# Attention feeding two MoE layers on one core: another order of the first nine units' turns, more load buffers, and low parts of w_out made by VectorE

## The chip, the cores and the metric

One Trainium2 chip, one of its cores. The metric is the device time of one execution in microseconds; lower is better.

## The reference, cut to what matters

Inputs are q, k, v of shape (4, 8, 576, 64) and four weights, w_in and w_out of each of two layers. All is float32. The weights are (512, 2048) and (2048, 512).

```python
q_d, k_d, v_d = (a.reshape(B, H, 144, 4, D).mean(axis=3) for a in (q, k, v))
out_up = np.repeat(sm_attn(q_d, k_d, v_d), 4, axis=2)       # softmax attention of the pooled rows
scores = np.where(abs(i - j) < 4, q @ k.T / 8, -1e9)
out_local = softmax(scores) @ v
x = (out_up + out_local), as (2304 tokens, 512)
x = (h - tanh(h)) @ w_out     with h = x @ w_in
out = (h * cos(h)) @ w2_out   with h = x @ w2_in
```

## The kernel before, in words

**Attention** is done in 36 units (`UNITS`, lines 41 to 45), nine for each of the four batches: a *local* unit is 116 queries of all eight heads against 64 keys for each half of them, a *pooled* unit is 72 pooled queries of four heads against 144 pooled keys. The first nine (0 to 8, `FIRST = 8`) are local 0 to 3, pooled 4 to 7, local 8. A unit passes through these steps, and the name of each is that of a function:

- `scores(u)` on TensorE (L405, L411; pooled L421) into a pair of PSUM banks. For u up to 8 the pair is `u % 4`, so scores(u) wait until gather(u - 4) has emptied it. One or more matmuls on a tile of zeros (`keep_warm`, L388, here called fills) go before.
- `top_score` (L724) and `maximum` (L730) on VectorE, `exponentials` on ScalarE (L589, eight activations for a local unit, four for a pooled one), then `guard` (L737), `invert` (L743) and `normalise` (L749) on VectorE.
- `transposes` on TensorE (L430, L436), `evacuate` on ScalarE (L599), `mixes` on TensorE (L452, L460), `gather` on VectorE (L770 to L790), which writes or adds into x.

The pooled sums of batch 0 are made by VectorE for k (`pool_k`, L797, L799, from kf) and by POOL for q (from qf) and v (v4_0, 72 rows of 8 KB; `sum_of_four`, L944, L947): first the four pairs of q, then eight sums of v, four for each half of the heads. Semaphore `pooled` counts them; mixes of pooled units 4 and 5 need the first four of v, units 6 and 7 all eight. Those of batches 1 to 3 are made by POOL from chunks (`chunk`, sixteen for a batch, two buffers; SP issues a load when the chunk two before has been summed).

**The layers.** x is split into xh and xl (`split_x`, L611 on ScalarE, L812 on VectorE), each weight into hi and lo, and each product is three float32r matmuls. `hidden(s)` (L485) is twelve matmuls into h; step s is column block `s % 16` of tile `s // 16` (384 tokens; six tiles a layer). ScalarE and VectorE make g = h - tanh(h) and its two parts (`tanh_of_h` L617, `g_of_h` L819, `g_hi` L629, `g_lo` L827), and `contract(s)` (L510) adds twelve matmuls into four banks. TensorE runs two steps of `hidden` ahead. It uses banks 0 to 3, so the first contract waits for gather(8), which empties banks 0 and 1. Units 9 to 35 are spread into these steps by place (two places a step): scores at place 5(u - 9), transposes 3 places later, mixes and gather 4 later.

**The weights** of layer 1 come in four groups of each kind, wi_0 to wi_3 and wo_0 to wo_3. A group has four blocks (pieces) of 128x512. The hi part is a copy with rounding, the lo part the raw block less the hi part. Group wi_0: VectorE hi (L803), VectorE lo of two (L807), POOL lo of two (L970). wi_1: POOL both (L974, L970). wo_0, wo_1, wi_2, wo_2, wi_3, wo_3: ScalarE hi (`hi_pieces`, L658, semaphore `hi_act`), POOL lo (`lo_of_act`, L970, semaphore `wo_split` or `wi_split`). POOL's order is q and v sums, wi_0, wo_0, wi_1, then for each of batch 1's sixteen chunks the chunk and one lo piece, then wo_3's four. hidden(4n) waits for wi_n, contract(4n) for wo_n.

**Order before.** The queues are written out by hand. In turn k of eleven (0 to 10) TensorE does fills, transposes(k-2), scores(k), mixes(k-3); VectorE top_score(k), guard(k-1), maximum(k), invert and normalise(k-1), gather(k-3), and at fixed turns pool_k and pieces of wi_0; ScalarE evacuate(k-2), exponentials(k). After the turns ScalarE splits x and makes wo_0's hi parts, TensorE does hidden(0), mixes(8), hidden(1).

**Loads.** Local units have a buffer for q, k and v each (`LBUF`, L49): unit 0 buffer 0, unit 1 buffer 1, unit 2 buffer 2, unit 3 buffer 1 again, all others buffer 0. All loads are issued by SP in one order (L296 to L376); a load into a used buffer waits for the scores (q, k) or mixes (v) of the unit before in it, and everything behind it on SP waits too.

Of the kernel before, what the change touches and what calls it, by code (L numbers as in the profile page):

```python
# [49 lines left out]
LBUF[1], LBUF[2], LBUF[3] = 1, 2, 1  # L50
# [52 lines left out]
def build(nc, qx, kx, vx, qf, kf, v4, w_in, w_out, w2_in, w2_out, const, out):  # L103
    with ExitStack() as ctx:
# [32 lines left out]
        qb, kb, vb = ([at(f"{name}{i}", o + skip, shape, F32) for i, o in enumerate((182, 112, 120))]  # L137
# [22 lines left out]
        qk_ld = [sem(f"qk_ld{i}") for i in range(3)]  # L160
        v_ld = [sem(f"v_ld{i}") for i in range(3)]
# [64 lines left out]
        def wi_hi_of(n, kc):  # L226
            return wi_hi[:, n * KC + kc, :]

# [13 lines left out]
        def _(sp):  # L242
# [57 lines left out]
            load_qk(2)  # L300
            load_fours(kf, kf_0, kf_ld, 0)
            load_fours(qf, qf_0, qf_ld, 0)
            load_v(1)
# [3 lines left out]
            load_fours(qf, qf_0, qf_ld, 1)  # L307
            for c in range(2):
                sp.dma_start(v4_0[c][0:QH, :, :], v4[0, c]).then_inc(v4_ld[c], 16)
            load_v(3)  # L310
# [16 lines left out]
            sp.wait_ge(mixed, after(4))  # L327
# [53 lines left out]
        def _(pe):  # L381
# [107 lines left out]
            def contract(s):  # L489
                m, t, c = s // STEPS, s // FC, s % FC  # L490
                first, last = c == 0, c == FC - 1
                if t % TILES == 0 and c % 4 == 0:
                    pe.wait_ge(wo_split, after(16 * m + c + 4))
# [40 lines left out]
            FILL = {0: 7, 1: 3, 2: 10, 3: 4}  # L534
            for k in range(FIRST + 3):
                if k <= FIRST:
                    pe.wait_ge(gathered, after(bank_user(k) + 1))
                    keep_warm(FILL.get(k, 1), banks(k))
                if k == 0:
                    pe.wait_ge(const_ready, 2)  # L540
                if 0 <= k - 2 <= FIRST:
                    transposes(k - 2)
                if k <= FIRST:
                    scores(k)
                if 0 <= k - 3 < FIRST:
                    mixes(k - 3)
# [12 lines left out]
            hidden(0)  # L559
            mixes(FIRST)  # L560
            hidden(1)
# [13 lines left out]
        def _(sc):  # L575
# [84 lines left out]
            HI_AT = {1: (1, True), 3: (2, False), 5: (2, True), 7: (3, False), 9: (3, True)}  # L660
            for k in range(FIRST + 3):
                if 0 <= k - 2 <= FIRST:
                    evacuate(k - 2)
                if k <= FIRST:
                    exponentials(k)
            for kc in range(KC):
                split_x(0, kc)
            hi_pieces(0, True)
# [8 lines left out]
            for s in range(-AHEAD, STEPS - AHEAD):  # L677
                if s > 0 and s % FC == 0:
                    evacuate_out(s // FC - 1)
                attention(2 * s)  # L680
                tanh_of_h(s + AHEAD)
                attention(2 * s + 1)
                g_hi(s + AHEAD)
                if s in HI_AT:
                    hi_pieces(*HI_AT[s])
                for t, steps in XH_AT.items():
                    for kc in range(KC):
                        if steps[kc] == s:
                            split_x(t, kc)
# [21 lines left out]
        def _(ve):  # L711
# [96 lines left out]

            def split_x(t, kc):
                ve.wait_ge(xh_done, after(KC * t + kc + 1))  # L810
                cols = slice((t % 2) * NT, (t % 2 + 1) * NT)
                nc.vector.tensor_tensor(xl[t % 2][:, kc, :], x[:, kc, cols], xh[t % 2][:, kc, :].bitcast(F32),  # L812
                                        ALU.subtract).then_inc(xl_done, 1)
# [53 lines left out]
            for k in range(FIRST + 3):  # L867
                if k <= FIRST:
                    top_score(k)
                if 0 <= k - 1 <= FIRST:  # L870
                    guard(k - 1)
                if k <= FIRST:
                    maximum(k)
                if 0 <= k - 1 <= FIRST:
                    invert(k - 1)
                    normalise(k - 1)
                if 0 <= k - 3:
                    gather(k - 3)
                if k in (2, 4):
                    pool_k(k - 2)  # L880
                    pool_k(k - 1)
                if 7 <= k < 9:
                    hi_piece(2 * k - 14)
                    hi_piece(2 * k - 13)
                if k == 9:
                    lo_piece(0)
                    lo_piece(1)
            for kc in range(KC):
                split_x(0, kc)
            gather(FIRST)  # L890
# [12 lines left out]
            for s in range(-AHEAD, STEPS - AHEAD):  # L903
                if s > 0 and s % FC == 0:
                    evacuate_out(s // FC - 1)
                attention(2 * s)
                g_of_h(s + AHEAD)
                attention(2 * s + 1)
                g_lo(s + AHEAD)
                for t, steps in XL_AT.items():  # L910
                    for kc in range(KC):
                        if steps[kc] == s:
                            split_x(t, kc)
# [22 lines left out]
        def _(gp):  # L936
# [3 lines left out]
            counts = {"part": 0, "pooled": 0, "hi": 0, "act": 0}  # L940
# [36 lines left out]
            def lo_of_act(n, c, out_weights):  # L977
                counts["act"] += 1
                gp.wait_ge(hi_act, after(counts["act"]))
# [27 lines left out]
            order = [(1, True), (2, False), (2, True), (3, False)]  # L1007
            for n in range(CHUNKS):
                chunk(1, n)
                w, out_weights = order[n // 4]  # L1010
                lo_of_act(w, n % 4, out_weights)
            for c in range(KC):
                lo_of_act(3, c, True)
# [41 lines left out]
```

## Time and profile before

| | us |
|---|---|
| median of 3 runs | 946.05 |
| lowest, highest | 943.25, 947.99 |
| profiled execution | 944.53 |
| its span, first to last instruction | 942.4 |
| TensorE busy in it | 915.7 |
| VectorE busy | 544.4 |
| ScalarE busy | 390.1 |
| POOL busy | 188.9 |
| mean granted TensorE clock | 0.982 |

The span is the time from the first to the last instruction of the profiled execution, 2.1 us less than its time. In the rows below PE is TensorE's matmuls, PEld its weight loads, DVE VectorE, ACT ScalarE, SP the engine that issues the DMAs. PEclk is the granted TensorE clock, 1.00 being 2.4 GHz. A bracket at the end of a row gives the idle time before it and what ended it. A row with a count merges neighbours of one kind, so its time is that of the whole group, and groups overlap a little.

### The profile page before, as it was taken

What the parts mean: (1) busy time and instruction counts of PE and PEld (TensorE: products, weight loads), DVE (VectorE), ACT (ScalarE), POOL (GpSimd) and SP (SyncE); (2) the same over time, 40 slices, a digit from 0 to 9 for tenths busy, and PEclk for the clock granted to TensorE, in tenths of its full rate; (3) what the DMA queues carried; (4) which work ended last, traced back from release to release, by engine and by line L of the source; (5) the groups of instructions that cost most, each with busy time, mean ns of one, the idle gap of its engine ahead of it and who ended that gap; (6) DMA issues with size and microseconds to landing.
All of it is one profiled execution on the core that took longest, in us unless ns stands there. A gap on an engine that the chain in (4) does not pass through costs nothing.

```text
span 942.4 us, 15991 instructions
## 1 busy us (share of the span) xinstructions
PE 915.7 (97%) x6267; PEld 849.1 (90%) x6267; DVE 544.4 (58%) x1088; ACT 390.1 (41%) x1063; POOL 188.9 (20%) x222
## 2 busy tenths in 40 slices
PE   7689989999999999999999999999999999999998
PEld 5578889999999999999999999989989999899897
DVE  4564355344435444443225498677677777777765
ACT  5355543454334434343223254343344444444343
POOL 1467831142001420000038960000000000000000
PEclk9579999999999999999999999999999999999999
DMA  8944200243202330020124331001001000000000
GB/s 279 335 152 123 82 27 36 87 137 93 71 1 71 120 105 1 19 83 1 35 100 138 110 112 34 13 22 34 34 1 34 34 1 1 34 1 1 34 1 33
DMA packets 30530, 62.00 MB, mean 66 GB/s; under 512 B 2856, under 2 KB 6056, under 8 KB 30312
## 3 DMA queue, kind: packets, MB, share of 16 engines
q1 hardware_dynamic: 30456, 60.99, 19.6%
q8 instruction: 49, 0.80, 0.3%
q14 instruction: 25, 0.20, 0.1%
HBM read 51.54 MB, written 9.44 MB: 65 GB/s over the span
## 4 chain that ended last, share of the span: by engine, by line
PE 92%; DVE 3%; ACT 2%; POOL 2%; issue 1%; DMA 0%; DVEq 0%; SPq 0%; ACTq 0%
PE ps L485 41%; PE ps L529 21%; PE ps L510 21%; PE ps L411 2%; PE ps L421 1%; PE ps L452 1%; PE ps L460 1%; PE ps L430 1%; PE ps L388 1%; ACT pr_all L589 1%; PE ps L436 1%; DVE stats L724 1%; PE ps L405 1%; POOL chunk L944 0%; POOL vd L947 0%
## 5 line engine op out<-in xcount | busy, mean ns | idle before, releaser
L485 PE MATMUL ps<-xh,wi_hi 128*128 128x384 f32 x768 | 262.1, 341 | 0.0
L485 PE MATMUL ps<-xh,wi_lo 128*128 128x384 f32 x768 | 258.0, 336 | 0.0
L485 PE MATMUL ps<-xl,wi_hi 128*128 128x384 f32 x768 | 257.4, 335 | 0.0
L485 PEld LDWEIGHTS ps<-xh,wi_hi 128*128 128x128 f32 x768 | 144.4, 188 | 7.2 <-issue 1.1
L485 PEld LDWEIGHTS ps<-xl,wi_hi 128*128 128x128 f32 x768 | 144.4, 188 | 4.1
L485 PEld LDWEIGHTS ps<-xh,wi_lo 128*128 128x128 f32 x768 | 144.1, 188 | 0.0
L629 ACT ACTIVATE gh<-rem 128x384 fp32r<-128x384 f32 x96 | 50.5, 526 | 212.2 <-PE ps L529 141.4
L510 PE MATMUL ps<-gh,wo_hi 128*128 128x384 f32 x384 | 133.1, 347 | 2.2 <-POOL wo_lo L970 2.0
L819 DVE TENSOR_TENSOR fn<-ps,fn 128x384 f32<-128x384 f32 x96 | 53.3, 555 | 132.2 <-ACT fn L617 132.1
L510 PE MATMUL ps<-gl,wo_hi 128*128 128x384 f32 x384 | 129.1, 336 | 0.0
L510 PE MATMUL ps<-gh,wo_lo 128*128 128x384 f32 x384 | 129.0, 336 | 0.0
L529 PE MATMUL ps<-wo_hi,gl 128*128 128x512 f32 x288 | 113.9, 396 | 0.0
L529 PE MATMUL ps<-wo_lo,gh 128*128 128x512 f32 x288 | 113.7, 395 | 0.0
L529 PE MATMUL ps<-wo_hi,gh 128*128 128x512 f32 x288 | 111.9, 389 | 0.0
L617 ACT ACTIVATE fn<-ps 128x384 f32<-128x384 f32 x96 | 47.5, 495 | 146.2 <-PE ps L485 146.2
L835 DVE TENSOR_SCALAR fn<-ps 128x384 f32<-128x384 f32 x96 | 53.4, 556 | 63.6 <-PE ps L485 63.6
L827 DVE TENSOR_TENSOR gl<-fn,gh 128x384 fp32r<-128x384 f32 x96 | 62.8, 654 | 41.7 <-ACT gh L629 41.4
L589 ACT ACTIVATE pr_all<-ps,stats 128x64 f32<-128x64 f32 (+1 forms) x176 | 55.7, 337 | 72.5 <-DVE stats L730 72.5
L510 PEld LDWEIGHTS ps<-gh,wo_hi 128*128 128x128 f32 x384 | 72.4, 188 | 5.6 <-POOL wo_lo L970 2.3
L629 ACT ACTIVATE gh<-fn 128x384 fp32r<-128x384 f32 x96 | 50.7, 528 | 59.1 <-DVE fn L819 58.5
L944 POOL TENSOR_TENSOR chunk<-chunk 128x288 f32<-128x288 f32 (+1 forms) x48 | 39.0, 812 | 175.2 <-PE ps L421 79.5
L510 PEld LDWEIGHTS ps<-gl,wo_hi 128*128 128x128 f32 x384 | 72.5, 189 | 0.0
(89 smaller groups left out, 1243.4 us busy)
## 6 DMA issues: line engine op xcount, KB each, us to landing
wi_raw<-w_in_in SPq DMA_DIRECT2D x32, 256.0 KB, 4.1
wo_raw<-w_out_in SPq DMA_DIRECT2D x8, 1024.0 KB, 7.1
qb<-qx_in SPq DMA_DIRECT2D x20, 256.0 KB, 3.1
kb<-kx_in SPq DMA_DIRECT2D x20, 256.0 KB, 3.8
vb<-vx_in SPq DMA_DIRECT2D x20, 256.0 KB, 2.8
y_between<-stage SPq DMA_DIRECT2D x6, 768.0 KB, 4.6
x<-y_between SPq DMA_DIRECT2D x6, 768.0 KB, 4.7
out<-stage SPq DMA_DIRECT2D x18, 256.0 KB, 2.1
```

The costliest lines, as they stand in the source:

```text
L388: MM(ps[:, bank, :], warm[:, 0:P], warm[:, :], start=True, stop=True)
L411: mm = MM(ps[rows, bank + slot // 4, slot % 4 * KW:(slot % 4 + 1) * KW], qb[i][rows, cols], kb[i][rows, cols], start=False, stop=(slot % 4 ...
L485: mm = MM(ps[:, h_bank(s), 0:NT], w, xx[:, kc, :], start=(n == 0), stop=(n == last))
L510: mm = MM(ps[:, j, 0:NT], w[:, c % 4, cols], gg[:, :], start=(first and n == 0), stop=(last and n == 2))
L529: mm = MM(ps[:, out_bank(t, j), :], gg[:, cols], w[:, c % 4, :], start=(first and n == 0), stop=(last and n == 2))
L589: e = nc.scalar.activation(p_u[0:n, c * w:(c + 1) * w], src, ACT.Exp, scale=scale, bias=negmax[0:n, u % 2, c:c + 1], accum_out=sums[0:n, u ...
L617: nc.scalar.activation(fn[s % 2][:, :], ps[:, h_bank(s), 0:NT], ACT.Tanh).then_inc(f_done, 1)
L629: nc.scalar.activation(gh[s % 3][:, :], g[:, :], ACT.Copy).then_inc(gh_done, 1)
L819: nc.vector.tensor_tensor(fn[s % 2][:, :], h, fn[s % 2][:, :], ALU.subtract).then_inc(g_done, 1)
L827: nc.vector.tensor_tensor(gl[s % 3][:, :], g[:, :], gh[s % 3][:, :].bitcast(F32), ALU.subtract).then_inc(gl_done, 1)
L835: nc.vector.tensor_scalar(fn[s % 2][:, :], ps[:, h_bank(s), 0:NT], 1.0 / TWO_PI, MAGIC, ALU.mult, ALU.add).then_inc(u_done, 1)
L944: TT(rows[:, 0:2 * w], rows[:, 0:2 * w], rows[:, 2 * w:4 * w], ALU.add).then_inc(pool_part, 1)
```

## The change

In the first turns: turn k, now -1 to 9, has scores(k+1), mixes(k-2), transposes(k-1) on TensorE, in this order; guard, invert, normalise(k-1), top_score and maximum(k+1), gather(k-2) on VectorE; evacuate(k-2), exponentials(k) on ScalarE. pool_k and the pieces of wi_0 move with them. Unit 8's exponentials come after the split of x; its guard, invert and normalise after VectorE's part of the split; its transposes after hidden(0), its mixes after hidden(1), its evacuation after tanh of step 0, its gather at step 0. The fills are 7, 2, 8, 3, then 1. ScalarE's wo_0 hi parts move behind g_hi(0).

Buffers: units 1, 2, 3 and 8 have each their own, 1 to 4; the two new ones lie where xh and xl of tile 1 come later. Units 9 and on use buffer 0. SP's order: qk of unit 2 goes behind kf's and qf's first half, v of unit 3 ahead of v4; wo_3 is loaded after two mixes in place of four.

Lo parts: those of wo_2 (two pieces each in steps 6 and 7) and wo_3 (steps 10 and 11) are made by VectorE, behind g_lo of step 8, 9, 12 and 13. POOL does wo_1 and wi_2 with the first eight chunks, wi_3 with every second of the other eight, and nothing behind them.

```diff
-LBUF[1], LBUF[2], LBUF[3] = 1, 2, 1
+LBUF[1], LBUF[2], LBUF[3], LBUF[8] = 1, 2, 3, 4
-        qb, kb, vb = (... enumerate((182, 112, 120))]
+        qb, kb, vb = (... enumerate((182, 112, 120, 152, 158))]
+        HI_ACT = {-2: (0, True), 1: (1, True), 3: (2, False), 5: (2, True), 7: (3, False), 9: (3, True)}
+        def hi_count(n, out_weights):
+            return KC * list(HI_ACT.values()).index((n, out_weights))
SP
             load_v(0)
-            load_qk(2)
             load_fours(kf, kf_0, kf_ld, 0)
             load_fours(qf, qf_0, qf_ld, 0)
+            load_qk(2)
...
             load_fours(qf, qf_0, qf_ld, 1)
+            load_v(3)
             for c in range(2):
                 sp.dma_start(v4_0[c][0:QH, :, :], v4[0, c]).then_inc(v4_ld[c], 16)
-            load_v(3)
-            sp.wait_ge(mixed, after(4))
+            sp.wait_ge(mixed, after(2))
             load_wo(0, 3, w_out)
TensorE
                 if t % TILES == 0 and c % 4 == 0:
-                    pe.wait_ge(wo_split, after(16 * m + c + 4))
+                    if m == 0 and c >= 8:
+                        pe.wait_ge(lo_dve, after(2 + c - 4))
+                    else:
+                        pe.wait_ge(wo_split, after((8 if m else 0) + c + 4))
-            FILL = {0: 7, 1: 3, 2: 10, 3: 4}
-            for k in range(FIRST + 3):
-                if k <= FIRST:
-                    pe.wait_ge(gathered, after(bank_user(k) + 1))
-                    keep_warm(FILL.get(k, 1), banks(k))
-                if k == 0:
-                    pe.wait_ge(const_ready, 2)
-                if 0 <= k - 2 <= FIRST:
-                    transposes(k - 2)
-                if k <= FIRST:
-                    scores(k)
-                if 0 <= k - 3 < FIRST:
-                    mixes(k - 3)
+            FILL = {0: 7, 1: 2, 2: 8, 3: 3}
+            for k in range(-1, FIRST + 2):
+                if k + 1 <= FIRST:
+                    pe.wait_ge(gathered, after(bank_user(k + 1) + 1))
+                    keep_warm(FILL.get(k + 1, 1), banks(k + 1))
+                    if k + 1 == 0:
+                        pe.wait_ge(const_ready, 2)
+                    scores(k + 1)
+                if 0 <= k - 2:
+                    mixes(k - 2)
+                if 0 <= k - 1 < FIRST:
+                    transposes(k - 1)
             hidden(0)
+            transposes(FIRST)
+            hidden(1)
             mixes(FIRST)
-            hidden(1)
ScalarE
-            for k in range(FIRST + 3):
-                if 0 <= k - 2 <= FIRST:
+            for k in range(FIRST + 2):
+                if 0 <= k - 2:
                     evacuate(k - 2)
-                if k <= FIRST:
+                if k < FIRST:
                     exponentials(k)
             for kc in range(KC):
                 split_x(0, kc)
-            hi_pieces(0, True)
+            exponentials(FIRST)
                 tanh_of_h(s + AHEAD)
+                if s == -AHEAD:
+                    evacuate(FIRST)
                 attention(2 * s + 1)
                 g_hi(s + AHEAD)
-                if s in HI_AT:
-                    hi_pieces(*HI_AT[s])
+                if s in HI_ACT:
+                    hi_pieces(*HI_ACT[s])
VectorE
+            for k in range(-1, FIRST + 2):
+                if 0 <= k - 1 < FIRST:
                     guard(k - 1)
                     invert(k - 1)
                     normalise(k - 1)
+                if k + 1 <= FIRST:
+                    top_score(k + 1)
+                    maximum(k + 1)
+                if 0 <= k - 2:
+                    gather(k - 2)
+                if k in (1, 3):
                     pool_k(k - 1)
+                    pool_k(k)
+                if k in (6, 7):
+                    hi_piece(2 * k - 12)
+                    hi_piece(2 * k - 11)
+                if k == FIRST:
                     lo_piece(0)
                     lo_piece(1)
             for kc in range(KC):
                 split_x(0, kc)
-            gather(FIRST)
+            guard(FIRST)
+            invert(FIRST)
+            normalise(FIRST)
...
+                if s == 0:
+                    gather(FIRST)
                 attention(2 * s)
                 g_of_h(s + AHEAD)
                 attention(2 * s + 1)
                 g_lo(s + AHEAD)
+                if s in (6, 7):
+                    lo_of_out(2, 2 * s - 12)
+                    lo_of_out(2, 2 * s - 11)
+                if s in (10, 11):
+                    lo_of_out(3, 2 * s - 20)
+                    lo_of_out(3, 2 * s - 19)
POOL
-            order = [(1, True), (2, False), (2, True), (3, False)]
-            for n in range(CHUNKS):
+            for n in range(8):
                 chunk(1, n)
-                w, out_weights = order[n // 4]
-                lo_of_act(w, n % 4, out_weights)
-            for c in range(KC):
-                lo_of_act(3, c, True)
+                lo_of_act(*((1, n, True) if n < 4 else (2, n - 4, False)))
+            for n in range(8, CHUNKS):
+                chunk(1, n)
+                if n % 2:
+                    lo_of_act(3, (n - 8) // 2, False)
```

The new `lo_of_out(n, c)` waits for ScalarE's hi piece of the same block (`hi_act`, by `hi_count`) and is one subtraction of 128x512 on VectorE, counted on `lo_dve`, which contract(8) and contract(12) now await.

## Rows read from the trace of the kernel before

**Rows 1.** The page: the span, and the busy time of each engine.

```profile
span 942.4 us, 15991 instructions
...
PE 915.7 (97%) x6267; PEld 849.1 (90%) x6267; DVE 544.4 (58%) x1088; ACT 390.1 (41%) x1063; POOL 188.9 (20%) x222
```

**Rows 2.** Busy time by stretch: the stretch, its length, each engine's busy us (instructions), PEclk, DMA share, GB/s.

```profile
20.00:40.00 20.00, 11.91 (x160) 8.98 (x162) 12.05 (x26) 9.45 (x44) 12.80 (x20) 0.69 0.87 289
...
40.00:60.00 20.00, 16.06 (x137) 13.45 (x135) 13.22 (x29) 9.63 (x35) 5.10 (x4) 0.55 0.79 276
...
100.00:120.00 20.00, 16.56 (x120) 15.01 (x118) 6.60 (x13) 8.84 (x24) 17.69 (x21) 0.91 0.22 62
```

**Rows 3.** TensorE in order of time, unit 5's turn: start, us, line, operation, count, idle before.

```profile
21.34 0.51 PE L388 MATMUL ps<-warm 128*128 128x512 f32 x1 [1.92 <-DVE x L770]
...
22.86 0.69 PE L452 MATMUL ps<-pt,vb 64*64 64x58 f32 x32
...
25.94 0.50 PE L388 MATMUL ps<-warm 128*128 128x512 f32 x1 [2.39 <-DVE x L770]
```

**Rows 4.** TensorE in order of time, fills that begin two turns near 40 us.

```profile
36.90 0.79 PE L388 MATMUL ps<-warm 128*128 128x512 f32 x1 [1.81 <-DVE x L770]
...
42.41 0.79 PE L388 MATMUL ps<-warm 128*128 128x512 f32 x1 [1.38 <-DVE x L788]
```

**Rows 5.** VectorE in order of time, the same turn as in rows 3, and pool_k.

```profile
22.97 0.75 DVE L724 TENSOR_REDUCE stats<-ps 72x4 f32<-72x576 f32 x1 [1.69 <-PE ps L421]
...
24.52 0.82 DVE L749 TENSOR_TENSOR pr<-pr,stats 128x512 f32<-128x512 f32 x1
...
25.25 0.63 DVE L770 COPY x<-ps 128x464 f32<-128x464 f32 x1
...
26.65 0.98 DVE L797 TENSOR_TENSOR kf<-kf 128x288 f32<-128x288 f32 x1
```

**Rows 6.** ScalarE in order of time: first and last of unit 0's exponentials, first evacuation.

```profile
9.01 0.31 ACT L589 ACTIVATE pr<-ps,stats 128x64 f32<-128x64 f32 x1 [6.40 <-DVE stats L730]
...
11.06 0.35 ACT L589 ACTIVATE pr<-ps,stats 128x64 f32<-128x64 f32 x1
...
14.14 0.64 ACT L599 ACTIVATE pt<-ps 128x512 f32<-128x512 f32 x1
```

**Rows 7.** POOL in order of time: qf's second half, last sum of v4.

```profile
22.10 0.80 POOL L944 TENSOR_TENSOR qf<-qf 128x288 f32<-128x288 f32 x1 [7.30 <-DMA qf<-qf_in]
...
35.23 0.45 POOL L947 TENSOR_TENSOR vd<-v 72x128 f32<-72x128 f32 x1
```

**Rows 8.** Busy time by stretch, columns as in rows 2.

```profile
8.00:12.00 4.00, 4.00 (x47) 3.37 (x46) 1.99 (x7) 2.68 (x17) 0.23 (x1) 1.00 1.04 385
...
20.00:22.00 2.00, 0.66 (x4) 0.59 (x5) 1.25 (x3) 2.00 (x15) 0.00 (x0) 1.00 0.80 187
```

**Rows 9.** POOL in order of time: the last run of four lo pieces.

```profile
122.00 5.02 POOL L970 TENSOR_TENSOR wo_lo<-wo_raw,wo_hi 128x512 fp32r<-128x512 f32 x4
```

**Rows 10.** VectorE in order of time: wi_lo, g_lo of turn 7, g_lo of turn 9.

```profile
53.27 1.28 DVE L807 TENSOR_TENSOR wi_lo<-wi_raw,wi_hi 128x512 fp32r<-128x512 f32 x2
...
109.87 0.54 DVE L827 TENSOR_TENSOR gl<-fn,gh 128x384 fp32r<-128x384 f32 x1
...
122.45 4.98 DVE L827 TENSOR_TENSOR gl<-fn,gh 128x384 fp32r<-128x384 f32 x1
```

**Rows 11.** TensorE in order of time: its waits behind the first hidden.

```profile
71.79 0.66 PE L430 MATMUL ps<-eye_r,pr_all 128*128 128x128 f32 x4 [0.97 <-DVE pr_all L749]
...
112.00 0.44 PE L510 MATMUL ps<-gh,wo_hi 128*128 128x384 f32 x1 [2.02 <-POOL wo_lo L970]
...
120.94 0.74 PE L460 MATMUL ps<-pr_all,vd 72*64 72x72 f32 x16 [2.37 <-POOL vd L947]
```

**Rows 12.** TensorE in order of time: first matmul of hidden(0) and of contract(0).

```profile
57.73 0.52 PE L485 MATMUL ps<-xh,wi_hi 128*128 128x384 f32 x1
...
66.50 0.33 PE L510 MATMUL ps<-gh,wo_hi 128*128 128x384 f32 x1
```

More of the change, by code:

```diff
@@ L135, in build @@
         rem = [at(f"rem{i}", 182 + 1.5 * i, [P, NT], F32) for i in range(2)]
-        qb, kb, vb = ([at(f"{name}{i}", o + skip, shape, F32) for i, o in enumerate((182, 112, 120))]
+        qb, kb, vb = ([at(f"{name}{i}", o + skip, shape, F32) for i, o in enumerate((182, 112, 120, 152, 158))]
                       for name, skip, shape in (("qb", 0, [P, 512]), ("kb", 2, [P, 512]), ("vb", 4, [P, DM])))
@@ L159, in build @@
         v4_ld = [sem(f"v4_ld{c}") for c in range(2)]
-        qk_ld = [sem(f"qk_ld{i}") for i in range(3)]
-        v_ld = [sem(f"v_ld{i}") for i in range(3)]
+        qk_ld = [sem(f"qk_ld{i}") for i in range(5)]
+        v_ld = [sem(f"v_ld{i}") for i in range(5)]
         chunk_ld = [sem(f"chunk_ld{i}") for i in range(2)]
@@ L658, in hi_pieces @@
                     nc.scalar.activation(hi, raw, ACT.Copy).then_inc(hi_act, 1)
-            HI_AT = {1: (1, True), 3: (2, False), 5: (2, True), 7: (3, False), 9: (3, True)}
-            for k in range(FIRST + 3):
-                if 0 <= k - 2 <= FIRST:
+            for k in range(FIRST + 2):
+                if 0 <= k - 2:
                     evacuate(k - 2)
-                if k <= FIRST:
+                if k < FIRST:
                     exponentials(k)
@@ L807, in lo_piece, with lo_of_out @@
                 nc.vector.tensor_tensor(wi_lo[:, c, :], wi_raw[:, c, :], wi_hi_of(0, c).bitcast(F32), ALU.subtract).then_inc(lo_dve, 1)
+            def lo_of_out(n, c):
+                ve.wait_ge(hi_act, after(hi_count(n, True) + c + 1))
+                nc.vector.tensor_tensor(wo_lo[n][:, c, :], wo_raw[n][:, c, :], wo_hi[n][:, c, :].bitcast(F32),
+                                        ALU.subtract).then_inc(lo_dve, 1)
             def split_x(t, kc):
@@ L865, in evacuate_out @@
                     nc.vector.tensor_copy(stage2[:, 2, :], ps[:, out_bank(t, 2), :]).then_inc(ev_dve, 1)
[L867 to L870, printed above, removed]
+            for k in range(-1, FIRST + 2):
+                if 0 <= k - 1 < FIRST:
                     guard(k - 1)
-                if k <= FIRST:
-                    maximum(k)
-                if 0 <= k - 1 <= FIRST:
                     invert(k - 1)
                     normalise(k - 1)
[L877 to L880, printed above, removed]
-                    pool_k(k - 1)
[L882 to L885, printed above, removed]
+                if k + 1 <= FIRST:
[4 more added lines that the diff above has]
+                if k in (1, 3):
+                    pool_k(k - 1)
+                    pool_k(k)
[3 more added lines that the diff above has]
+                if k == FIRST:
                     lo_piece(0)
@@ L939, in _ @@
             TT = nc.gpsimd.tensor_tensor
-            counts = {"part": 0, "pooled": 0, "hi": 0, "act": 0}
+            counts = {"part": 0, "pooled": 0, "hi": 0}
             def sum_of_four(rows, w, dst):
@@ L977, in lo_of_act @@
             def lo_of_act(n, c, out_weights):
-                counts["act"] += 1
-                gp.wait_ge(hi_act, after(counts["act"]))
+                gp.wait_ge(hi_act, after(hi_count(n, out_weights) + c + 1))
                 lo_piece(n, c, out_weights)
```

## The prediction

> **What bounds the kernel now.** The page first: TensorE is busy 97% of a span of 942.4 us [rows 1]. The same view cut into stretches shows where the rest lies: TensorE works 11.91 us of the 20 between 20 and 40 us, 16.06 of the next 20 (much of it stretched, at a granted clock of 0.55, so mostly 1.2 GHz), and 16.56 between 100 and 120 us [rows 2]. Behind 125 us there is nothing to win; whatever brings TensorE to that point earlier moves the end by as much. So the question is when the first `hidden` starts (57.73 us [rows 12]) and how TensorE gets from there to 125 us.
>
> TensorE's and VectorE's instructions in order of time show what paces the first units. A turn starts with a fill, when a gather has freed a pair of banks: 21.34, next 25.94, so 4.60 us at full clock [rows 3], and 36.90 to 42.41, so 5.51 us, at half [rows 4]. VectorE stands inside the same ring: `top_score` at 22.97 waits for the scores, then come guard, maximum, invert, normalise at 24.52, and only then the gather at 25.25, which lets TensorE on [rows 5]. The two take turns; each idles while the other works.
>
> **The change, part by part.**
>
> 1. *Turns.* The new ring is: gather(k-3) ends, fill and scores(k+1), `top_score`, maximum, gather(k-2). Guard, invert and normalise of k-1 run beside the scores, the mix beside top and maximum. At full clock for a pooled unit: fill and scores 1.0 (21.34 to 22.86 less 0.53 for the transposes) [rows 3], but normalise with its forerunners takes 1.1 to 1.4, so 1.3; top and maximum 0.85; gather 0.65 [rows 5]; handing over 0.1: 2.9 us in place of 4.6. ScalarE needs 2.34 for eight exponentials (9.01 to 11.35) and 0.6 for an evacuation [rows 6], 2.95 in a local turn, about the same. TensorE's own work in a turn is 2.2 (21.34 to 22.86 and the mix's 0.69 [rows 3]); at half clock twice that, 4.4, is the bound, in place of 5.5.
>
> 2. *Where the turns then wait.* I walk the new order by these durations. Scores(0) end near 8.0 as before, exponentials(0) keep their time [rows 6]; scores(2) end at 13.5, transposes(0) at 14.1, scores(3) at 16.3; VectorE does two `pool_k` (1.5) before guard(1), so gather(0) ends at 18.6 and turn 3 starts there, where the old one for unit 4 started at 21.34. Gathers then end at 21.2; at 26.1 (two more `pool_k`, 2.3 beside POOL's work, one instruction of them 0.98 [rows 5], stand before guard(3)); 28.8; 32.2; 35.6; 38.3. Two of these meet POOL: its sums of the pooled values, which began behind qf's second half at 22.10, are ready four by four, near 30.8 and at 35.7 [rows 7]. Mixes(4) cannot start before the one, mixes(6) not before the other. Mixes(7) end at 39.5 to 40.5, their gather 0.9 later; the higher values count one hold of VectorE by POOL's two wi_lo pieces. x is split, and hidden(0) starts at **42.0** if the clock stays full. If it is at half in turns 5 to 8, as it is now for the turns of that time [rows 4], these take 4.4 each and it starts at 45.5. I take **43.5**, nearer the first since TensorE's idle share in the turns falls: 14.2 earlier than 57.73. The other counts of fills (3, 10, 4 become 2, 8, 3) are in these times.
>
> 3. *Loads.* SP stood first for scores(1), then for mixes(1). With a buffer per unit it issues everything up to wo_1 by about 16 us. The engines move 385 GB/s around 10 us anyway [rows 8], and qf's second half has the same 5.4 MB (by the sizes of the tiles) up to its end, so I leave POOL's start at 22.10: it could be 2 us earlier or, see rival A, much later. Behind it the weights come into a stretch with room (187 GB/s in 20 to 22 [rows 8]): nothing waits for them there, so 0. Unit 9's queries, issued near 39 behind wi_2 and wo_2, land near 45 and are needed near 50; if they came behind one wi block more, that is 2.7 us of the cover's 5.
>
> 4. *After the first hidden: a loss.* Let H be its start. Unit 8's exponentials now run after x is split, from H+0.4 to H+2.75. Normalise(8) ends at H+4.0, transposes(8) wait for it, and TensorE idles about 1.8. ScalarE's four wo_hi pieces move from ahead of hidden(0) behind g_hi(0), H+5.8; POOL's four wo_lo pieces (5.02 for four [rows 9]) therefore run from H+6.4 to H+11.6, and contract(0) needs them. VectorE's g_lo(1), ready at H+9.6, reads two SBUF tiles beside that run. The nearest row: at 122.45 such an instruction, 0.54 at 109.87, took 4.98 and ended with POOL's run of four that had begun at 122.00 [rows 9, 10]. So g_lo(1) ends at H+12.2, gather(8), behind it on VectorE, at H+12.9, and contract(0), which waits for that gather, starts at H+12.9; it is H+8.8 now (66.50 less 57.73 [rows 12]). Loss 4.1; with no hold by POOL 2.9. The Trainium skill, SBUF — State Buffer, in its part on engine ports, says that an operation of VectorE with two SBUF inputs and one of GpSimd that reads SBUF exclude each other for the whole instruction; the 4.98 us agrees.
> Exponentials(9) follow at about the same distance as now, so the wait of 0.97 before transposes(9) [rows 11] becomes about 1.3: loss 0.3.
>
> 5. *POOL and VectorE share the low parts.* Eight of POOL's lo pieces go from POOL, about 1.3 each (a quarter of 5.02). TensorE's wait before 120.94 was 2.37, for the last pooled value chunk [rows 11]. From chunk 10 on, whose load is paced by mixes(11) as now, three pieces fewer stand before chunk 15, 3.9 us; the loads of the chunks, two in flight, give back part, and it is ready some 1 us before TensorE asks. Gain **2.4**. POOL's later start of part 4 (5 us in relation to H) is taken up before chunk 8 by spots where it already stood for loads and for ScalarE.
> The wait before 112.00 was 2.02, so contract(8) was due at 109.98 [rows 11]. VectorE now makes these pieces, 0.64 each (1.28 for two), but the second pair stands behind g_lo(9), which runs at 109.87, behind unit 12's normalise [rows 10]. 109.87 + 0.54 + 1.28 = 111.7: the wait shrinks only to 1.7, gain **0.3**; if a chunk's sum holds each piece the wait is up to 4. The third group's pieces (turns 10, 11) are ready well before contract(12): 0. SP's wo_3 load waits for mix 1 in place of 3: 0, since it is needed far later.
>
> **Sum.** 14.2 - 4.1 - 0.3 + 2.4 + 0.3 = 12.5 us earlier. The profiled execution took 944.53, so 932.0; the median of the runs shown is 946.05, by which it is 933.6. I say **933**.
>
> **Rivals.**
>
> *A. The transfers crowd each other.* In order, qf's second half would have landed near 17 (5.4 MB at 385 GB/s from 2.6 us), but POOL had it at 22.10 [rows 7] with the v4 loads behind it: later transfers may take from earlier ones. Now 5 MB more are queued by 16 us. At worst v4 lands when all 11.8 MB are through, 34 us, POOL's sums end at 45 in place of 35.7, and 9.3 of the gain is lost: 942. Against it: the low 187 GB/s [rows 8] speak for v4's own layout (72 rows) as the cause, which stays. Chance 0.15, half of it within 0.5% of no change.
>
> *B. The clock, which makes it slower.* TensorE would idle after mixes(7) and after hidden(0), where it is dense now, with a clock that was low for most of 40 to 60 us [rows 2]. If it stays low behind the gaps, each group of twelve matmuls takes 4.2 in place of 2.1. The 12.5 us are used up after six such groups beyond the idle they fill; at two groups more it is 950. Against it: in 20 to 22 us TensorE worked 0.66 of 2 us and kept the full clock [rows 8]. Chance 0.04.
>
> *C. VectorE and POOL hold each other through the first tile.* Each VectorE piece, and the g chain behind it, waits for an operation of POOL, 1.3. Four of them lie ahead of contract(8): 5 to 6 us back, 939. One row of 4.98 for it; g_lo at 0.54 at 109.87, between POOL's sums, against [rows 10]. Chance 0.10.
>
> *D. More than I say.* Full clock, no hold at g_lo(1), qf 2 us earlier: H at 40.5, contract(0) at H+11.7: 17.2 - 2.9 + 2.7 = 17.0, so 929. Chance 0.11.
>
> **Numbers.** The forecast has 0.60, 929 to 938 by the bounds of parts 2 and 4. The range 927 to 942 leaves out B and the tails. About 0.5%, 4.7 us, is what a measurement of this kernel can tell from no change: faster 0.60 + 0.11 + 0.10 + 0.07 = 0.88, same 0.08, slower 0.04.
>
> **What would show it.** Turns of about 3 us from 18 us on; the first hidden at 42 to 46; mixes(6) near 36, released by POOL's vd; a gap of some 1.8 before transposes(8); contract(0) some 13 after hidden(0) with a stretched g_lo ahead of it; no wait for vd near 109; contract(8) still waiting 1 to 3, now for VectorE. A hidden(0) later than 48 with qf or v4 late would be A; a clock of 0.5 beyond it B; several VectorE pieces over 1 us C. If TensorE's stretch from 125 us to the end, the same work, took another time, all of this would be beside the point.

## The result, and the profile after

| 20 runs each | before | changed |
|---|---|---|
| median, us | 947.49 | 944.56 |
| lowest, highest | 943.25, 949.12 | 941.67, 947.53 |
| profiled execution | 944.53 | 945.70 |

The ratio is 0.9972 (95% interval 0.9961 to 0.9983): 2.9 us less, where 12.5 were forecast (933 us, range 927 to 942). Both kernels spread over 6 us from run to run, and in the changed one with the mean granted clock: the five runs at 0.980 took 944.7 to 947.5, the four at 0.989 or more 941.7 to 942.3. The profiled execution of before lies below its median and the changed one's above, so these two traces show the changed kernel 1.2 us *longer*. They are still good for saying where the time is. From scores(13), the last point of the table below, to the end they take the same, 818.5 and 818.9 us, so all of the difference lies ahead of it, as the prediction had assumed.

The page of the changed kernel: the span, TensorE's busy time, and the granted clock in 40 slices.

```profile
span 943.8 us, 15983 instructions
...
PE 916.4 (97%) x6263; PEld 849.6 (90%) x6263; DVE 551.1 (58%) x1096; ACT 389.5 (41%) x1063; POOL 179.9 (19%) x214
...
PEclk9698989999999999999999999999999999999999
```

TensorE's busy time is within 0.7 us of that in rows 1. Busy time by stretch (columns as in rows 2):

```profile
20.00:40.00 20.00, 16.69 (x244) 12.95 (x240) 17.51 (x38) 10.37 (x48) 13.99 (x21) 0.74 1.03 337
...
80.00:100.00 20.00, 17.62 (x167) 16.88 (x168) 7.05 (x17) 10.08 (x32) 11.44 (x14) 0.83 0.26 84
...
100.00:120.00 20.00, 11.82 (x80) 10.72 (x80) 7.46 (x14) 9.18 (x23) 13.22 (x16) 0.90 0.22 69
...
120.00:140.00 20.00, 20.00 (x132) 18.22 (x129) 10.15 (x21) 5.40 (x16) 0.65 (x1) 0.84 0.07 20
```

Between 20 and 40 us TensorE now works 16.69 us in place of 11.91 [rows 2]. But between 100 and 120 us it works 11.82 in place of 16.56, and in 80 to 100 and 120 to 140 us the mean granted clock is 0.83 and 0.84. The start was won, and later it was lost again. TensorE's instructions in order of time show it at fixed points of the program:

```profile
48.12 0.33 PE L491 MATMUL ps<-xh,wi_hi 128*128 128x384 f32 x1
...
58.76 0.45 PE L519 MATMUL ps<-gh,wo_hi 128*128 128x384 f32 x1 [0.49 <-POOL wo_lo L993]
...
63.82 0.66 PE L436 MATMUL ps<-eye_r,pr_all 128*128 128x128 f32 x4 [0.60 <-DVE pr_all L759]
...
82.38 1.12 PE L458 MATMUL ps<-pr_all,vb 64*64 64x58 f32 x32 [2.39 <-ACT pr_all L608]
...
87.44 0.63 PE L411 MATMUL ps<-mask_r,eye_r 128*128 128x256 f32 x2
...
107.88 0.44 PE L519 MATMUL ps<-gh,wo_hi 128*128 128x384 f32 x1 [1.47 <-DVE wo_lo L821]
...
119.57 1.25 PE L466 MATMUL ps<-pr_all,vd 72*64 72x72 f32 x16 [6.71 <-POOL vd L970]
...
124.89 1.24 PE L427 MATMUL ps<-kd,qd 64*72 64x144 f32 x8
```

These are, in turn, the first matmul of hidden(0), of contract(0), transposes(9), mixes(10), scores(11), contract(8), mixes(12) and scores(13). Against the trace of before [rows 11, 12], and for three points not shown there its lines at 88.59, 91.40 and 123.90:

| | before | changed | difference |
|---|---|---|---|
| hidden(0) | 57.73 | 48.12 | -9.6 |
| contract(0) | 66.50 | 58.76 | -7.7 |
| transposes(9) | 71.79 | 63.82 | -8.0 |
| mixes(10) | 88.59 | 82.38 | -6.2 |
| scores(11) | 91.40 | 87.44 | -4.0 |
| contract(8) | 112.00 | 107.88 | -4.1 |
| mixes(12) | 120.94 | 119.57 | -1.4 |
| scores(13) | 123.90 | 124.89 | +1.0 |

Of the 8 us won at transposes(9), 4 are lost again up to scores(11) (1.8 of them by mixes(10), 2.2 behind), and 5 between contract(8) and scores(13). The largest single wait is 6.71 us, before mixes(12), for the last pooled value: the wait that the change was to remove, 2.37 before [rows 11]. POOL's own line shows why it is late:

```profile
96.57 0.46 POOL L970 TENSOR_TENSOR vd<-chunk 72x128 f32<-72x128 f32 x1
...
105.96 3.01 POOL L993 TENSOR_TENSOR wi_lo<-wi_raw,wi_hi 128x512 fp32r<-128x512 f32 x1 [8.93 <-ACT wi_hi L667]
...
108.93 0.74 POOL L967 TENSOR_TENSOR chunk<-chunk 72x256 f32<-72x256 f32 x1
...
118.97 0.45 POOL L970 TENSOR_TENSOR vd<-chunk 72x128 f32<-72x128 f32 x1
```

After chunk 9 (96.57) POOL stands 8.93 us for ScalarE's first wi_3 hi piece, and only after that piece's subtraction (stretched to 3.01 beside VectorE's work) comes chunk 10 at 108.93. The last value ends at 119.42. ScalarE makes the hi piece in program order, behind g_hi of step 9:

```profile
104.84 0.52 ACT L638 ACTIVATE gh<-fn 128x384 fp32r<-128x384 f32 x1
...
105.26 2.19 ACT L667 ACTIVATE wi_hi<-wi_raw 128x512 fp32r<-128x512 f32 x4
```

In the kernel before, the same POOL work stood in another order. Chunk 10, the first lo piece of wi_3 behind chunk 12, and the second sum of chunk 15:

```profile
106.12 0.73 POOL L944 TENSOR_TENSOR chunk<-chunk 72x256 f32<-72x256 f32 x1 [1.84 <-DMA chunk<-v_in]
...
113.41 1.27 POOL L970 TENSOR_TENSOR wi_lo<-wi_raw,wi_hi 128x512 fp32r<-128x512 f32 x1
...
120.35 0.45 POOL L947 TENSOR_TENSOR vd<-chunk 72x128 f32<-72x128 f32 x1
```

ScalarE of the kernel before, its four wi_3 hi pieces:

```profile
108.83 2.19 ACT L658 ACTIVATE wi_hi<-wi_raw 128x512 fp32r<-128x512 f32 x4
```

There wi_3's first lo piece came at 113.41, 2.4 us after ScalarE had made all four hi pieces. The change took wo_2's lo pieces from behind chunks 8 to 11 and let wi_3's move up into their places, to where POOL reaches them 9 us before ScalarE has made their input. Six chunks stand behind that wait on POOL, and TensorE waits for the last of them.

### The profile page after: what moved, and what is told of

Read it like the earlier page. It is cut to its first block, busy times and chain, and to the rows that moved or that the text cites. A ratio compares the mean times of both kernels' runs of the same rounds, so it can differ in the third digit from the quotient of the medians.

```text
span 943.8 us, 15983 instructions
## 1 busy us (share of the span) xinstructions
PE 916.4 (97%) x6263; PEld 849.6 (90%) x6263; DVE 551.1 (58%) x1096; ACT 389.5 (41%) x1063; POOL 179.9 (19%) x214
## 4 chain that ended last, share of the span: by engine, by line
PE 92%; DVE 3%; ACT 2%; DMA 1%; POOL 1%; issue 1%; SPq 0%; ACTq 0%; DVEq 0%
PE ps L491 41%; PE ps L538 21%; PE ps L519 21%; PE ps L417 2%; PE ps L466 1%; PE ps L458 1%; PE ps L427 1%; PE ps L442 1%; ACT pr_all L598 1%; DMA kb<-kx_in 1%; PE ps L436 1%; DMA chunk<-v_in 1%; DVE stats L734 1%; PE ps L411 0%; DVE stats L747 0%
## 5 line engine op out<-in xcount | busy, mean ns | idle before, releaser
L519 PEld LDWEIGHTS ps<-gh,wo_lo 128*128 128x128 f32 x384 | 73.3, 191 | 0.0
```

Source lines behind the costliest of these rows:

```text
L519: mm = MM(ps[:, j, 0:NT], w[:, c % 4, cols], gg[:, :], start=(first and n == 0), stop=(last and n == 2))
```

## The experiments

Each ratio is to the kernel before, timed in turn with it on the same chip. That kernel's own median was 947.49 beside the changed kernel, 945.97 beside e1 to e4, 946.95 beside e5 to e8, and 946.99 beside e9 and e10. So kernels of different groups are compared by their ratios, times 946.5 us, and not by their medians.

**e1: wi_3 behind the chunks.**

```diff
             for n in range(8, CHUNKS):
                 chunk(1, n)
-                if n % 2:
-                    lo_of_act(3, (n - 8) // 2, False)
+            for c in range(KC):
+                lo_of_act(3, c, False)
```

> Changed kernel, but POOL sums chunks 8 to 15 first and makes wi_3's four lo pieces behind them. Theory (POOL's queue): in the changed kernel POOL stood 8.9 us for ScalarE's wi_3 hi piece with six chunks behind it, and TensorE's mixes(12) waited 6.7 us for the last of them, then ran 8 us at half clock. The last pooled value is ready before 113 us, the wait is under 0.5, and the profile is some 9 to 10 us shorter than the changed kernel's 943.8; median about 9 below before, ratio 0.990. Rival (the loads of the chunks set the pace): the wait only shrinks to 3 or more and the ratio stays at 0.994 or above.

Measured: 936.93 us, ratio 0.9898 (0.9875 to 0.9920). TensorE, contract(8) and mixes(12):

```profile
108.38 0.44 PE L519 MATMUL ps<-gh,wo_hi 128*128 128x384 f32 x1 [1.50 <-DVE wo_lo L821]
...
114.97 0.74 PE L466 MATMUL ps<-pr_all,vd 72*64 72x72 f32 x16 [1.60 <-POOL vd L970]
```

The wait falls from 6.71 to 1.60, where under 0.5 was expected, and the clock does not fall behind it: from mixes(12) to scores(13) it is 2.96 us in place of 5.32. The profile is 7.6 us shorter, not 9 to 10, though its hidden(0) was 1.0 later. What is left of the wait are the loads of the chunks, so the rival keeps that much. POOL, chunks 10 and 12:

```profile
103.12 0.73 POOL L967 TENSOR_TENSOR chunk<-chunk 72x256 f32<-72x256 f32 x1 [6.43 <-DMA chunk<-v_in]
...
106.95 1.97 POOL L967 TENSOR_TENSOR chunk<-chunk 72x256 f32<-72x256 f32 x1 [1.33 <-DMA chunk<-v_in]
```

Chunk 10 now waits for its load, until 103.12; in the changed kernel it began at 108.93. So of the 8.93 us for which POOL stood there, some 6 delayed the chunks, and the rest would have been a wait for this load. Four lines in another order are worth 7.0 us (0.9972 less 0.9898), more than all that the change brought.

**e2: the turns alone.** The share of the lo pieces and POOL's order are those of before, all else is the changed kernel.

```diff
-                    if m == 0 and c >= 8:
-                        pe.wait_ge(lo_dve, after(2 + c - 4))
-                    else:
-                        pe.wait_ge(wo_split, after((8 if m else 0) + c + 4))
+                    pe.wait_ge(wo_split, after(16 * m + c + 4))
...
-                if s in (6, 7):
-                    lo_of_out(2, 2 * s - 12)
...
+            order = [(1, True), (2, False), (2, True), (3, False)]
+            for n in range(CHUNKS):
+                chunk(1, n)
+                w, out_weights = order[n // 4]
+                lo_of_act(w, n % 4, out_weights)
+            for c in range(KC):
+                lo_of_act(3, c, True)
```

> The reordered turns, buffers, loads and ScalarE's wo_0 as in the changed kernel, but all lo pieces on POOL in the old order. Theory: contract(0) near 58.8 as in the changed kernel; the last pooled value comes near 116 to 117, mixes(12) wait about 4 us; time about 2 below the changed kernel, ratio to before 0.994 to 0.996. Rival (the start's gain is lost for another reason than the new POOL order): the same as the changed kernel, 0.997, with the same wait.

Measured: 942.58, ratio 0.9951 (0.9934 to 0.9969). contract(8) and mixes(12):

```profile
108.60 0.44 PE L516 MATMUL ps<-gh,wo_hi 128*128 128x384 f32 x1 [2.29 <-POOL wo_lo L984]
...
117.50 0.74 PE L466 MATMUL ps<-pr_all,vd 72*64 72x72 f32 x16 [3.88 <-POOL vd L961]
```

mixes(12) wait 3.88, as expected about 4. The turns alone gain 4.6 us (0.49% of 946), more than together with the other half.

**e3: the share alone,** on the kernel before: VectorE's lo pieces and POOL's new order as in the diff of the change.

> The kernel before with only the new share of lo pieces and POOL's new order. Theory: POOL stands for ScalarE's wi_3 hi piece (about 109 us) ahead of chunk 10, the last pooled value comes 1 to 3 us later than in the kernel before, mixes(12) wait 3.5 to 5 in place of 2.4; ratio 1.001 to 1.003. Rival (my forecast): the wait of 2.4 goes, ratio 0.997.

Measured: 949.78, ratio 1.0035 (1.0019 to 1.0051): slower than before by 3.3 us (by the ratio). POOL's first wi_3 lo piece, then mixes(12):

```profile
109.39 3.00 POOL L989 TENSOR_TENSOR wi_lo<-wi_raw,wi_hi 128x512 fp32r<-128x512 f32 x1 [8.03 <-ACT wi_hi L666]
```

```profile
123.28 1.25 PE L465 MATMUL ps<-pr_all,vd 72*64 72x72 f32 x16 [6.97 <-POOL vd L966]
```

The wait on ScalarE (8.03) and the one before mixes(12) (6.97) are there without the new turns. This refutes my forecast of the part, which had 2.4 us gained.

**e10: the share alone, with wi_3 behind the chunks.** e3 with e1's edit.

> e3_share_only with POOL's wi_3 lo pieces behind chunk 15. Theory: all that made e3 slower than before was POOL's place for wi_3; the wait before mixes(12) falls from 7.0 to about 1.6 (loads of the chunks), ratio to before 0.997 in place of 1.0035. Rival (VectorE's pieces cost something by themselves): ratio 1.000 or above.

Measured: 942.58, ratio 0.9953 (0.9936 to 0.9970). mixes(12):

```profile
120.95 0.74 PE L465 MATMUL ps<-pr_all,vd 72*64 72x72 f32 x16 [1.55 <-POOL vd L966]
```

The wait is 1.55, and the share of the lo pieces, so ordered, gains 4.4 us where e3 lost 3.3. VectorE's pieces cost nothing that shows; POOL's order was the whole loss. It gains 1.6 us more than I expected, and the two profiles differ by as much in one place. In the kernel before, the clock was low behind the wait before contract(8) [rows 11], 0.59 on average from 112 to 116 us, and contract(8) with transposes(12) took 4.24 us; here, behind a wait of 1.58, they take 2.65. One profile of each does not show that the other runs differ so.

**e4: what the clock takes.**

```diff
                 else:
+                    if u == 12:
+                        keep_warm(28, bank + 1)
                     pe.wait_ge(pooled, after(12 + CHUNKS * b if b else 8 + 4 * hs))
```

> Changed kernel with 28 matmuls on the zero tile (6.0 us) put into TensorE's wait before mixes(12); nothing is computed with them. Theory (part of the loss is clock): mixes(12) start when they did (119.6), but contract(9), scores(13) and hidden(12) behind them run at 2.4 GHz, 3 us are saved, ratio to before about 0.994. Rival (the clock costs nothing beyond the wait): 0.997 as the changed kernel.

Measured: 940.35, ratio 0.9950 (0.9930 to 0.9970). TensorE, mixes(12) and scores(13):

```profile
116.25 0.77 PE L468 MATMUL ps<-pr_all,vd 72*64 72x72 f32 x16 [0.28 <-POOL vd L972]
...
119.24 0.71 PE L427 MATMUL ps<-kd,qd 64*72 64x144 f32 x8
```

From contract(8) to mixes(12) it is 11.68 us (104.57 to 116.25) against 11.69 in the changed kernel: the wait is as long, filled with work that computes nothing. But from mixes(12) to scores(13) it is 2.99 in place of 5.32, and up to contract(10) 5.83 in place of 8.82. After the empty wait the twelve matmuls of contract(9) run at 1.2 GHz, and 3.0 us are lost in all. By the ratios this kernel is 2.1 us faster than the changed one, with intervals that just overlap; the median itself is the wrong measure, for in this profile contract(8) is already 3.3 us early, ahead of all fills: contract(0) was at 57.51, 1.25 early, and the clock did not fall behind the wait of 2.39 before mixes(10), as it did in the changed kernel's profile. So of e1's 7.0 us some 2 to 3 are clock, and the rest is wait.

**e5: the evacuation first.** In the changed kernel ScalarE does this at step 3 and 4:

```profile
79.24 0.53 ACT L638 ACTIVATE gh<-fn 128x384 fp32r<-128x384 f32 x1 [3.19 <-DVE fn L834]
...
79.67 2.17 ACT L667 ACTIVATE wi_hi<-wi_raw 128x512 fp32r<-128x512 f32 x4
...
81.75 0.57 ACT L608 ACTIVATE pr_all<-ps 128x512 f32<-128x512 f32 x1
```

g_hi(5), the four wi_2 hi pieces, then the evacuation for which mixes(10) wait 2.39 us; behind that wait the clock falls, and contract(4) takes 4.0 (83.43 to 87.44). The old order was the same, but there the evacuation began 2.9 us behind transposes(10) (87.96 and 85.04), here 4.5 (81.75 and 77.24), and mixes(10) waited 0.86. e5 is e1 and:

```diff
                 attention(2 * s)
+                if s == 4:
+                    hi_pieces(2, False)
                 tanh_of_h(s + AHEAD)
...
-                if s in HI_ACT:
+                if s in HI_ACT and s != 3:
```

> e1_wi3_last, and ScalarE makes the four wi_2 hi pieces behind the evacuation of unit 10 instead of ahead of it. Theory (a second loss behind the first hidden is ScalarE's order): mixes(10) wait 0.3 in place of 2.4, and the clock does not fall to half behind them, so contract(4) takes 2.1 in place of 4.3; 3 to 4 us below e1, ratio to before 0.986. Rival (TensorE only meets later waits earlier: contract(8) for VectorE, mixes(12) for the chunks): these waits grow by what is saved, ratio 0.989.

Measured: 936.18, ratio 0.9883 (0.9864 to 0.9901), with an interval that overlaps e1's. mixes(10), mixes(12) and scores(13):

```profile
80.03 0.69 PE L458 MATMUL ps<-pr_all,vb 64*64 64x58 f32 x32 [0.32 <-ACT pr_all L608]
...
111.49 0.74 PE L466 MATMUL ps<-pr_all,vd 72*64 72x72 f32 x16 [1.53 <-POOL vd L972]
...
116.00 0.71 PE L427 MATMUL ps<-kd,qd 64*72 64x144 f32 x8
```

The wait is gone (0.32) and the clock stays behind it, yet the time hardly moves. The profiles show why it can be so. Up to mixes(12) e5 is 3.5 us ahead of e1 (111.49 against 114.97), of which 1.3 was there at hidden(0). The wait before mixes(12) did not grow (1.53 against 1.60), so the rival's reason is not seen. But behind it the clock fell in e5 and not in e1: from mixes(12) to scores(13) it is 4.51 us against 2.96, and 1.6 of the gain are gone. By the ratios e5 is 1.4 below e1, in place of the theory's 3 to 4. This one is inconclusive.

**e6: fills in the first turns.** e5 and, for k in (4, 8) ahead of the transposes, a wait for exponentials(k-1) and `keep_warm(5, banks(k - 1))`.

> e5_evac_first with five fills each in TensorE's waits for normalise(3) and normalise(7) in the first turns; nothing is computed with them. Theory (my forecast of 43.5 for hidden(0) failed because the clock fell near 28 us): the clock stays at 1.0 from 20 to 36 us, hidden(0) starts near 45.5 in place of 48 to 49, ratio 0.984. Rival (VectorE's chain and its holds by POOL set hidden(0), not the clock): hidden(0) stays within 1 us of 48.5, ratio that of e5.

Measured: 933.21, ratio 0.9853 (0.9834 to 0.9872), about 3 us below e5 (its slowest run, 934.15, is below e5's fastest, 934.64). The fills, hidden(0), and the stretch from 28 to 36 us:

```profile
23.64 1.42 PE L394 MATMUL ps<-warm 128*128 128x512 f32 x5
...
45.25 0.52 PE L491 MATMUL ps<-xh,wi_hi 128*128 128x384 f32 x1
```

```profile
28.00:36.00 8.00, 6.53 (x131) 5.20 (x128) 7.76 (x17) 4.50 (x20) 5.96 (x8) 1.00 1.00 364
```

The clock is 1.00 there (0.50 in the same stretch of e5 and of the changed kernel) and hidden(0) starts at 45.25, against 47.88 in e5 and 48.12 in the changed kernel. Five kernels that do not differ ahead of hidden(0) (the changed one, e1, e2, e4, e5) have it between 46.46 and 49.56, so a difference of 1 to 2 us between two profiles says little; 45.25 lies outside. The low clock is worth some 2.9 us here. My 42.0 for a full clock is still missed by 3.25. Most of that stands in VectorE's lines of the same kernel, guard(7) and normalise(7), 0.15 and 0.75 elsewhere:

```profile
37.42 1.25 DVE L752 TENSOR_SCALAR stats<-stats 72x4 f32<-72x4 f32 x1
...
38.91 1.58 DVE L764 TENSOR_TENSOR pr<-pr,stats 72x576 f32<-72x576 f32 x1
```

**e7: wi_0's hi pieces by ScalarE.** e5 without VectorE's `hi_piece` in turns 6 and 7, and in ScalarE's turn 7:

```diff
                 if k < FIRST:
                     exponentials(k)
+                if k == 7:
+                    sc.wait_ge(wi_ld[0][0], 16 * KC)
+                    for c in range(KC):
+                        nc.scalar.activation(wi_hi_of(0, c), wi_raw[:, c, :], ACT.Copy).then_inc(hi_dve, 1)
```

> e5_evac_first, and ScalarE makes the four wi_0 hi pieces behind exponentials(7), where it stood idle, instead of VectorE in turns 6 and 7. Theory (VectorE's casts, and POOL's two wi_lo pieces that hold normalise(7) for 2.3 us, make turns 7 and 8 long): normalise(7) ends near 40 in place of 42.3, hidden(0) starts 2 us earlier than in e5, ratio 0.984. Rival (TensorE at half clock is the bound there): under 0.7 us earlier.

Measured: 933.82, ratio 0.9861 (0.9843 to 0.9880), 2.4 below e5. hidden(0), then guard(7) and normalise(7) on VectorE:

```profile
46.30 0.52 PE L491 MATMUL ps<-xh,wi_hi 128*128 128x384 f32 x1
```

```profile
38.16 0.21 DVE L753 TENSOR_SCALAR stats<-stats 72x4 f32<-72x4 f32 x1
...
38.62 1.57 DVE L765 TENSOR_TENSOR pr<-pr,stats 72x576 f32<-72x576 f32 x1
```

hidden(0) is 1.6 earlier than in e5, but e8, which does not differ from e7 ahead of it, has it at 48.09. So the gain at hidden(0) is not shown by the profiles; only the median speaks for it, and the intervals of e5 and e7 overlap. normalise(7) still takes 1.57 beside POOL's two wi_lo pieces, but guard(7) comes later, near the end of the first of them, and takes 0.21 in place of 1.24.

**e8: two more waits.** e7, all four wo_2 lo pieces in step 6, and `11: (1, 8, 12, 12)` in SP's table, which puts the loads of chunks 10 and 11 ahead of unit 16's values.

> e7_wi0_by_act, VectorE makes all four wo_2 lo pieces in step 6, and SP issues the loads of chunks 10 and 11 ahead of unit 16's values, not behind its wait for mixes(11). Theory: contract(8) no longer waits for VectorE (1.5) nor mixes(12) for POOL (1.6); ratio 0.981, near 928 us. Rival: the four pieces in one row delay gather(11) and the scores behind it, and nothing is gained against e7.

Measured: 932.88, ratio 0.9844 (0.9824 to 0.9864). Neither contract(8) nor mixes(12) waits any more. But the four pieces (VectorE), and scores(12) behind gather(11):

```profile
96.77 2.75 DVE L827 TENSOR_TENSOR wo_lo<-wo_raw,wo_hi 128x512 fp32r<-128x512 f32 x4
```

```profile
100.13 0.71 PE L427 MATMUL ps<-kd,qd 64*72 64x144 f32 x8 [1.74 <-DVE x L786]
```

hold gather(11), and scores(12) wait 1.74 for it. The time is 0.9 us below e7, which the intervals do not separate. Both theory (no more waits) and rival (gather(11) delayed) came in the trace; the 928 us of the theory did not.

**e9: the best of them.** e7, five fills in turn 4, the earlier chunk loads, and wo_2's pieces two and two again.

> e7_wi0_by_act with five fills in TensorE's wait for normalise(3), and the loads of chunks 10 and 11 ahead of unit 16's values; VectorE's wo_2 pieces stay two in step 6 and two in step 7. Theory: the clock stays full through the turns (2 us earlier), mixes(12) wait under 0.3 in place of 1.6, and gather(11) is not held by four pieces as in e8, where scores(12) waited 1.7 for it: ratio to before 0.981 to 0.982. Rival: the clock falls in spite of five fills, ratio 0.984 as e8.

Measured: 930.70, ratio 0.9821 (0.9797 to 0.9844). Two stretches, then hidden(0) and mixes(12):

```profile
20.00:40.00 20.00, 14.00 (x246) 10.41 (x247) 19.13 (x36) 11.98 (x49) 14.99 (x22) 0.98 1.03 336
...
100.00:120.00 20.00, 18.86 (x133) 17.63 (x131) 11.92 (x23) 11.71 (x29) 9.51 (x8) 1.00 0.14 39
```

```profile
45.60 0.52 PE L491 MATMUL ps<-xh,wi_hi 128*128 128x384 f32 x1
...
107.51 0.77 PE L466 MATMUL ps<-pr_all,vd 72*64 72x72 f32 x16
```

mixes(12) no longer wait, the clock is 0.98 in place of 0.74 from 20 to 40 us, and hidden(0) is at 45.60. That is no earlier than e6's 45.25, so the fills and ScalarE's wi_0 pieces do not add up there. contract(8) still waits 1.14 for VectorE. The ratio is the one expected, and its interval just reaches the rival's 0.984. This is some 14 us below the changed kernel by the ratios, and 16 below the kernel before (946.99 less 930.70).

## Why the prediction was wrong, point by point

**Part 1, the turns: right.** With the clock full (e6) the fills begin at 27.01, 30.28 and 33.35: 3.3 and 3.1 us, where my gathers had 2.7 and 3.4. Turn 3's fill begins at 19.19 in the changed kernel, forecast 18.6. (By rows 6 the eight exponentials end at 11.41, not 11.35; nothing hangs on it.)

**Part 2, hidden(0): right mechanism, 4.6 short** (9.6 earlier, not 14.2; 57.73 is itself the earliest of three profiles of that start, with 57.95 in e3 and 59.88 in e10). The clock fell (0.50 from 28 to 36 us) and took some 2.9 (48.12 less e6's 45.25), where 43.5 allowed 1.5 for it over 42.0: 1.4 of the miss. The larger part, 3.25, is there at full clock too. In e6 the gather of unit 5 ends at 36.84 (forecast 35.6), and then comes the hold by POOL, of which my walk counted at most one, of 1 us. It came twice. VectorE and POOL of the changed kernel:

```profile
39.37 1.24 DVE L747 TENSOR_SCALAR stats<-stats 72x4 f32<-72x4 f32 x1
...
40.85 1.57 DVE L759 TENSOR_TENSOR pr<-pr,stats 72x576 f32<-72x576 f32 x1
```

```profile
39.20 2.60 POOL L993 TENSOR_TENSOR wi_lo<-wi_raw,wi_hi 128x512 fp32r<-128x512 f32 x2 [4.44 <-DVE wi_hi L813]
```

guard(7) 1.24 and normalise(7) 1.57, while POOL's two wi_lo run from 39.20 to 41.80: 1.9 us over their usual times. The Trainium skill, SBUF — State Buffer, § Who interferes with whom, says that the one that starts first keeps the shared ports for its whole instruction; the trace agrees, guard(7) ends at 40.61 and POOL's first piece at 40.58. But the 4.98 us on which my part 4 leans [rows 9, 10] are longer than any one instruction of POOL there (1.3): that VectorE instruction got in at none of the seams of the run of four, while guard(7) here got in at the first.

**Part 3, the loads: right, rival A did not come.** qf's second half was there at 19.91 (22.10 before), POOL's sums ended at 34.76 (35.68 before). I had left this start where it was; 2 us earlier was named as possible.

**Part 4, behind hidden(0): right in kind, too dear.** contract(0) began 10.6 behind hidden(0), forecast 12.9: g_lo(1) at 56.43 took 1.13 and was not held until the end of POOL's run, and what contract(0) waited for in the end (0.49) were POOL's wo_lo pieces, not gather(8). Loss 1.9 in place of 4.1; the gap before transposes(8) was 0.71, not 1.8, and the 0.3 of exponentials(9) did not come (transposes(9) waited 0.60). The unforeseen loss of 4 us between transposes(9) and scores(11) belongs here: 1.5 more in the wait for an evacuation, which stood on ScalarE behind four hi pieces, and 2.2 of low clock behind it. I had taken everything behind transposes(9) as shifted as a whole.

**Part 5 is the step that failed.** "From chunk 10 on ... three pieces fewer stand before chunk 15": I counted instructions on POOL and not what each of them waits for. One of those left in front, wi_3's first, waits for ScalarE's hi piece of step 7. The trace of before had the number (ScalarE made them from 108.83, POOL was at chunk 9 before 103), so that wait of some 6 us could have been read ahead. In place of a gain of 2.4 the wait grew by 4.3 (6.71 less 2.37), and 3.0 us of half clock came on top (8.82 from mixes(12) to contract(10), 5.80 before). e1, e3 and e10 show this one place in POOL's queue to be the cause: with wi_3 behind the chunks, e1 is 7.0 us below the changed kernel, and e10 7.8 below e3, which has the old turns. The term was too large in another way as well: where that place is mended, the loads of the chunks still leave a wait of 1.55 to 1.60, not none, so by this wait it is worth 0.8 and not 2.4. The contract(8) term held: forecast wait 1.7, measured 1.47.

**The sum.** Turns 4.6 us faster (e2), share 3.3 slower (e3), together 1.3 by sum and 2.9 measured, within what the intervals allow. With part 5's place mended (e1) the time is 936.93, inside the forecast's range; that is in part luck, since hidden(0) was 4.6 short, part 4 gave 2.2 back and 4 us went where none were forecast. Rival B had named the price of a low clock rightly (4.14 for the twelve matmuls of contract(9)), but put it behind hidden(0), with a chance of 0.04; it came behind the waits before mixes(10) and mixes(12).

## What to carry to other kernels

When an instruction moves up in an engine's fixed order, ask first when its input is made: a piece that was harmless behind the urgent work becomes a gate in front of it. An engine's order should follow the due times of what waits for it, with the least urgent last. And a long wait of TensorE costs more than its length, since the work behind it runs at the lower clock: 5.3 in place of 3.0 us here. It did so behind all three of the longest waits before mixes(12) (3.88 in e2, 6.71, 6.97 in e3). Behind waits of 1.5 to 2.4 us it did in some profiles (2.39 in the changed kernel, 1.53 in e5) and not in others (2.39 in e4, 2.37 before, 1.56 in e6), so such a one is a risk and not a sure price.

## What the runs showed of the hardware that was not expected

A wait filled with matmuls that compute nothing made the work behind it faster: with 28 of them in the wait before mixes(12), of 6.71 us, the clock was full behind it, and the ratio went from 0.9972 to 0.9950 (intervals that just overlap). Five in turn 4 kept the clock at 1.00 from 28 to 36 us (e6), where the changed kernel had 0.50. The clock in the first turns is not the same in each run: contract(0) lay at 57.51, 58.76 and 59.65 in three kernels that do not differ before it (e4, changed, e1), with a granted clock of 0.79, 0.50 and 0.50 from 28 to 36 us and 0.64, 0.67 and 0.50 from 36 to 46. These 2 us are a good part of the 6 by which either kernel spreads.
